# Pair products by quarters of a chunk: 64x32 matmuls on eight places of the array

### What is the reference?

```python
batch, n_heads, seq, head_dim = (4, 8, 768, 48)
state = np.zeros((B, H, D, D))
for t in range(S):
    cur = np.einsum('bhd,bhe->bhde', u[None] * kt, vt)
    y[:, :, t] = np.einsum('bhd,bhde->bhe', rt, state + cur)
    state = wt[:, :, :, None] * state + np.einsum('bhd,bhe->bhde', kt, vt)
...
# x: 3072 x 384, w_in: 384 x 2048, w_out: 2048 x 384, in both layers
h = x @ w_in
g = np.where(h >= 1, h, np.where(h <= -1, 0.0, (h + 1) ** 2 / 4))      # layer 1
g = np.where(h > 0.0, h, np.exp(np.minimum(h, 0.0)) - 1.0)             # layer 2
y = g @ w_out
```

### What was edited?

Pair stages 0 and 2, and levels 1 to 4 of the groups that go level by level, are made by quarters of a chunk (32 steps). Each matmul has 32 weight columns and half as many moving columns, and writes 32 partitions; there are eight of them in place of four for each head pair and chunk. The products between two quarters, which the masks leave out, are no longer made. The counts of the semaphore g_filled follow. The first nine idle matmuls go to three banks in turn.

```diff
@@ count and choice
         def filled_after(k, g, stage):
-            return count_after(lambda i, s: 4, k, g, stage)
+            return count_after(lambda i, s: 8 if by_quarters(s) else 4, k, g, stage)
+
+        def by_quarters(stage):
+            what, l = stage
+            return 4 * 2 ** l <= QUARTER if what == "pair" else 1 <= l <= NL - 3
@@ levels, pair_products
+                        if by_quarters(("level", l)):
+                            for q in range(4):
+                                qs = slice(q * QUARTER, (q + 1) * QUARTER)
+                                first = j * PAD + q % 2 * (QUARTER // 2)
+                                out = product_banks(k, g, l)[qs, a, first:first + QUARTER // 2]
+                                last = mm(out.rearrange("p (n m) -> p n m", m=m), keys[:, qs],
+                                          odd_steps_of_quarter(g, l, a, j, q))
+                                if j == GP - 1:
+                                    last.then_inc(g_filled[g], 1)
+                            continue
@@ double levels, adjacent_and_ahead_products
+                width = QUARTER if by_quarters(stage) else HALF
+                n = width // (4 * m)
                 for j in range(GP):
                     for a in range(2):
-                        for h in range(2):
-                            keys = k_[g][a * PAD:(a + 1) * PAD, j * CH + h * HALF:j * CH + (h + 1) * HALF]
-                            out = work_banks[h * HALF:(h + 1) * HALF, 2 * a + j // 4, j % 4 * P:j % 4 * P + 3 * HALF // 2]
-                            last = mm(out.rearrange("p (two n t) -> p two n t", two=2, t=3 * m), keys,
-                                      steps_and_ahead(g, m, a, j, h))
+                        for part in range(CH // width):
+                            steps = slice(part * width, (part + 1) * width)
+                            keys = k_[g][a * PAD:(a + 1) * PAD, j * CH:(j + 1) * CH][:, steps]
+                            out = work_banks[steps, 2 * a + j // 4, j % 4 * P:j % 4 * P + 3 * HALF // 2]
+                            first = part * n % (HALF // (4 * m))
+                            last = mm(out.rearrange("p (two n t) -> p two n t", two=2, t=3 * m)[:, :, first:first + n, :], keys,
+                                      steps_and_ahead(g, m, a, j, part, width))
@@ idle matmuls
-            def keep_busy(n):
-                for _ in range(n):
-                    mm(up_bank[1][:, :], idle_work[:, 0:P], idle_work)
+            def keep_busy(n, outs=(up_bank[1],)):
+                for i in range(n):
+                    mm(outs[i % len(outs)], idle_work[:, 0:P], idle_work)
-            keep_busy(9)
+            keep_busy(9, (down_bank[0], down_bank[1], up_bank[1]))
```

More of the change, by code:

```diff
@@ L40 @@
 HALF = CH // 2
+QUARTER = CH // 4
 PAD = 64
@@ L428, in odd_steps, with odd_steps_of_quarter @@
             return steps.rearrange("p (n two m) -> p n two m", two=2, m=2 ** l)[:, :, 1, :]
+        def odd_steps_of_quarter(g, l, a, j, q):
+            steps = r_[g][a * PAD:(a + 1) * PAD, j * CH + q * QUARTER:j * CH + (q + 1) * QUARTER]
+            return steps.rearrange("p (n two m) -> p n two m", two=2, m=2 ** l)[:, :, 1, :]
         def blocks_of(buf, g, m, first, n, step=1):
@@ L443, in single_decays, with steps_and_ahead @@
             return bass.AP(b.tensor, b.offset + first * m, [b.ap[0], [4 * m, NR // (4 * m)]])
-        def steps_and_ahead(g, m, a, j, h):
-            b = r_[g][a * PAD:(a + 1) * PAD, j * CH + h * HALF + m:j * CH + (h + 1) * HALF]
-            return bass.AP(b.tensor, b.offset, [b.ap[0], [ahead[g].offset - r_[g].offset, 2], [4 * m, HALF // (4 * m)], [1, 3 * m]])
+        def steps_and_ahead(g, m, a, j, part, width):
+            b = r_[g][a * PAD:(a + 1) * PAD, j * CH + part * width + m:j * CH + (part + 1) * width]
+            return bass.AP(b.tensor, b.offset, [b.ap[0], [ahead[g].offset - r_[g].offset, 2], [4 * m, width // (4 * m)], [1, 3 * m]])
         def last_level(k, g, parity):
```

### What did one profiled run look like?

How to read it: one execution, slowest core, us unless ns; L and a number is a source line. 1 busy time by engine, 2 the same in 40 slices (tenths; PEclk the granted TensorE clock), 3 DMA queues, 4 the chain that set the end, 5 groups by cost and what they waited for, 6 DMA issues and landing times.

```text
span 984.7 us, 22361 instructions
## 1 busy us (share of the span) xinstructions
PE 974.6 (99%) x9722; PEld 799.1 (81%) x9722; DVE 589.2 (60%) x919; ACT 502.6 (51%) x896; POOL 48.7 (5%) x44
## 2 busy tenths in 40 slices
PE   8999999999999999999999999999999999999998
PEld 6899997888788888888888888888888888888886
DVE  6888878898888788877444545334334334333332
ACT  3665555454554535453556766445445544544444
POOL 6930000000000000000000000000000000000000
PEclk9999999999999999999999999999999999999999
DMA  8732312202220221112050100000100000000000
GB/s 313 247 118 88 116 71 93 83 17 81 98 82 2 103 80 78 69 47 98 1 193 33 33 33 0 33 33 1 33 33 33 32 1 33 33 1 0 33 1 33
DMA packets 24833, 61.67 MB, mean 63 GB/s; under 512 B 2464, under 2 KB 7200, under 8 KB 24736
## 3 DMA queue, kind: packets, MB, share of 16 engines
q1 hardware_dynamic: 24736, 60.25, 17.3%
HBM read 50.80 MB, written 9.44 MB: 61 GB/s over the span
## 4 chain that ended last, share of the span: by engine, by line
PE 95%; DVE 3%; DMA 1%; issue 1%; ACT 0%; SPq 0%; ACTq 0%; DVEq 0%
PE down_banks L707 42%; PE work_banks L707 29%; PE first_up_bank L707 22%; DVE att L1278 2%; PE work_banks L822 1%; PE work_banks L902 1%; DMA att<-wT_dram 1%; DVE work_banks L1290 0%; DVE att L1260 0%; DVE g_lo L1444 0%; DVE scratch L1468 0%; DVE att L1290 0%; DVE ynat L1406 0%; DVE ynat L1403 0%; DVE att L1339 0%
## 5 line engine op out<-in xcount | busy, mean ns | idle before, releaser
L707 PE MATMUL down_banks<-g_hi,wout_lo 128*128 128x512 f32 (+1 forms) x624 | 244.2, 391 | 0.1
L707 PE MATMUL down_banks<-g_lo,wout_hi 128*128 128x512 f32 (+1 forms) x624 | 235.3, 377 | 0.0
L707 PE MATMUL down_banks<-g_hi,wout_hi 128*128 128x512 f32 (+1 forms) x624 | 235.3, 377 | 0.0
L1444 DVE TENSOR_TENSOR g_lo<-scratch,g_hi 128x512 fp32r<-128x512 f32 (+1 forms) x192 | 128.2, 668 | 109.2 <-ACT g_hi L1027 109.0
L1027 ACT CAST g_hi<-scratch 128x512 fp32r<-128x512 f32 (+1 forms) x192 | 116.0, 604 | 95.9 <-PE down_banks L707 71.4
L1127 ACT ACTIVATE scratch<-first_up_bank,consts 128x512 f32<-128x512 f32 (+1 forms) x88 | 57.2, 650 | 193.3 <-PE first_up_bank L707 109.9
L707 PEld LDWEIGHTS down_banks<-g_hi,wout_lo 128*128 128x128 f32 x624 | 117.3, 188 | 26.6 <-DVE g_lo L1444 0.9
L707 PEld LDWEIGHTS down_banks<-g_hi,wout_hi 128*128 128x128 f32 x624 | 117.3, 188 | 23.4
L707 PEld LDWEIGHTS down_banks<-g_lo,wout_hi 128*128 128x128 f32 x624 | 117.5, 188 | 21.2
L1543 DVE SCALAR_TENSOR_TENSOR scratch<-scratch,work_banks 128x512 f32<-128x512 f32 x72 | 49.6, 688 | 133.4 <-ACT scratch L1199 133.4
L707 PE MATMUL first_up_bank<-x_hi,win_lo 128*128 128x512 f32 (+1 forms) x336 | 128.0, 381 | 0.6 <-ACT second_q L1134 0.3
(11 more groups left out here) (128 smaller groups left out, 1141.3 us busy)
## 6 DMA issues: line engine op xcount, KB each, us to landing
att<-rT_dram SPq DMA_DIRECT2D x12, 512.0 KB, 4.3
att<-kT_dram SPq DMA_DIRECT2D x12, 512.0 KB, 3.5
att<-wT_dram SPq DMA_DIRECT2D x12, 512.0 KB, 5.3
r_nat<-rN_dram SPq DMA_DIRECT2D x12, 384.0 KB, 4.5
k_nat<-kN_dram SPq DMA_DIRECT2D x12, 384.0 KB, 4.4
att<-vN_dram SPq DMA_DIRECT2D x12, 384.0 KB, 5.7
x_dram<-r_nat SPq DMA_DIRECT2D x18, 256.0 KB, 2.3
ynat<-x_dram SPq DMA_DIRECT2D x6, 768.0 KB, 4.2
```

Source lines behind the costliest of these rows:

```text
L707: return nc.tensor.matmul(out, lhsT, rhs, start=start, stop=stop, **kw)
L1444: nc.vector.tensor_tensor(g_of(g_lo, F), sum_of(F), g_of(g_hi, F).bitcast(F32), ALU.subtract).then_inc(glo_ready, 1)
```

### How long did it take before?

| what | value |
|---|---|
| time, median of 3 runs | 988.15 us (987.49 to 988.53) |
| span of the profiled execution | 984.7 us |
| PE busy | 974.6 us (99%), 9722 instructions |
| PEld (weight loads) busy | 799.1 us (81%) |
| DVE busy | 589.2 us (60%) |
| ACT busy | 502.6 us (51%) |
| POOL busy | 48.7 us (5%) |

### What was predicted before the run?

TensorE was taken to bound the kernel; pair stages at -6.0 us and level stages at -0.4 us, with a few tenths perhaps lost waiting for VectorE, were summed to about -5.5 us, giving 982.6 us, range 975 to 989.5.

### What happened to the run time?

The kernel now needs 2.7% more time.

The changed kernel takes 1013.24 us (median of 5 runs, 1009.75 to 1016.09), against 987.49 us of the kernel before (5 runs, 984.73 to 988.53). The ratio is 1.0269, with a 95% interval from 1.0245 to 1.0292: 26 us slower.

The account below looks back on a forecast made before the run.

Parts of the forecast that it names:

- the sum of stage times: Whole kernel: record-priced changes of 14 pair stages (-6.0 us) and 19 level stages (-0.4 us), summed to about -5.5 us.
- TensorE bounds the kernel: Where the change acts: PE ended last for 95% of the span, so TensorE's savings come nearly whole into the end time.
- The places are the limit: Changed stages: cost follows the wider columns at four places; eight places with half the columns would halve a stage or better.
- an estimated 7 ns a record: Changed stages: issue floor of weight load with matmul, at most 8.4 ns; 128 records and latency take 1.12 us.
- Pair stages, 14 x (1.12 - 1.55) = -6.0 us: Levels 0 and 2 of seven groups: each stage falls from 1.55 to 1.12 us, -6.0 us in all.
- Level stages, 19 x (1.12 - 1.14) = -0.4 us: The 19 changed level stages: each goes from 1.14 to 1.12 us, -0.4 us in all.
- few tenths: Where TensorE then waits for VectorE, which works no faster: a few tenths may be lost again.
- The strongest way to the other side: Changed stages: record issue costs 9.5 ns, level stages lose 5.7 us, pair stages win 1.5, end 992.3 us; slower overall 0.15.

### Why was the prediction wrong?

The forecast was 982.6 us, 5.5 us faster; measured were 1013.24 us, 26 us slower. The step that failed is the sum of stage times: it priced a stage by its records and put the supply of instructions at nothing. The main cause of the loss is this missing term: in the first tile TensorE ran out of instructions. Its stream comes in blocks of 256, and the quarter stages use twice as many instructions in about the same time. TensorE stood still 15 times with nothing to wait for that the profile shows, for 17.7 us, against 0.9 us before: 16.8 us of the 26. Behind the stops the granted clock fell from 2.4 to 1.2 GHz, worth 5 to 6 us by an estimate from the windows. The level stages themselves became 2.3 us longer.

That the count is the cause is shown by four kernels. With the level stages alone by quarters the kernel took 1015.82 us, against 985.65 us of the kernel before on that chip. With the same matmuls on the same eight places, but half of the work left out, so that the number of instructions was the old one, it took 983.59 us, and TensorE's stops for issue were 1.2 us in all. With the old matmuls on four places, each issued twice, it took 1015.36 us, and TensorE stopped at three of the first four instructions at which it stopped with the quarters. So it is the number of instructions, and not the eight places. With the pair stages alone by quarters it took 984.96 us, the time of before: there the stages by quarters begin at least 11.6 us apart, with matmuls of 512 columns between them. So the number counts only where it is wanted in a short time.

Point by point:

- TensorE bounds the kernel, so that what it saves or pays comes into the end time: right. The 26 us of its delay in the first tile are found again in the end time.
- The places are the limit, until the issue of a weight load with its matmul binds, at an estimated 7 ns a record: the kind of limit fits what was seen, the size was off. Without the 0.22 us of latency, 128 records took 1.04 us in a level stage (1.26 us), 8.1 ns each, and 1.16 us in a pair stage (1.38 us), 9.1 ns each. The Trainium skill, "TensorEngine Tiling (Array Packing)", section "Instruction Overhead", puts some 60 cycles on each matmul; at 2.4 GHz that would be 25 ns, an estimate. The trace has a third of that with matmuls on separate places, and the measurement decides.
- Pair stages, 14 x (1.12 - 1.55) = -6.0 us: the term was too large. They took 1.38 us, so 14 x (1.38 - 1.55) = -2.4 us. The trace has 1.74 us of it over 12 stages, the timed runs none that they can tell.
- Level stages, 19 x (1.12 - 1.14) = -0.4 us: they took 1.26 us, so 19 x 0.12 = +2.3 us. The stages alone were thus worth nothing, before any stop.
- The sum: -6.0 and -0.4 us are -6.4 us, and the "few tenths" for waits on VectorE had to be 0.9 us to make it -5.5 us.
- The strongest way to the other side, a fixed price of 9.5 ns for each record, gave 992.3 us. It had instructions in view, but as a price for each within the stage. The loss came in pieces of up to 3.73 us between blocks, and no row of a single stage shows such a price. The trace of the kernel before does hold a hint that was not read: TensorE stops for issue there too, for 0.89 us at 37.77 us, between matmuls of one group. The Trainium skill, "Runtime: NRT & Kernel Launch", section "Instruction fetch mechanics", calls the cost of going from one block to the next mostly hidden. In the kernel before, with 0.9 us of such stops, and in the later chunks the traces agree; in the first tile by quarters, with 17.7 us, they do not, and the measurement decides.

What stays open is why the stops differ in length. Those of the first 30 us (1.80, 1.29, 1.47 and 3.73 us) and the one of 2.29 us at 168.44 us lie where the DMA engines are busy to 0.88 and more, which suggests that the blocks queue behind the data. But the stops at 58.40 and 63.51 us took 1.58 and 1.27 us with the DMA engines busy to 0.01 and less, so a queue behind data can't be the whole cause. No run here moved a data transfer out of the way. Nor were the other banks of the first nine idle matmuls tested alone: with the pair stages alone they stood in the kernel too, and it took the time of before.

### What carries over to other kernels?

Before cutting matmuls into smaller ones, count the instructions of the densest stretch as well as the time of a stage. Here stages of 128 weight loads and 128 matmuls cost nothing where they began 11.6 us or more apart, and 26 us where many of them began 3 to 7 us apart. Stops for issue that fall in the middle of a stage, at a constant count of instructions from each other, are the sign. Doubling an instruction without changing its shape is a cheap way to ask for the same stop.

### What did the runs show of the hardware?

- In two kernels TensorE stops at the same instruction of the stream though the instructions differ: behind 12 matmuls of level 2 both with 64x32 tiles at eight places and with 64x64 tiles at four. From one stop to the next the changed kernel issued some 128 matmuls with their weight loads (125 to 128 in the single gaps), or a multiple of that.
- After its stops TensorE went on at 14.11, 19.31, 23.70 and 29.35 us, so that in this stretch a block came every 4.4 to 5.7 us. From 110 to 160 us, with the DMA engines busy to 0.19, the changed kernel issued 1501 matmuls and 1502 weight loads, a block each 4.3 us, and was busy for 48.04 of the 50 us.
- A matmul record of f32 with 32 weight columns and 16 moving columns cost 8.1 ns over eight places, and 8.0 ns where only half as many were issued (64 in 0.73 us, less 0.22 us of latency). One with 32 moving columns on four places had 8.4 ns. So in these kernels eight places give almost nothing over four at this size, and a stage by quarters pays only where the moving columns are many, as the 96 of the pair stages.
- Behind the stops of 1.27 and 2.29 us the granted clock was still 1.00 when TensorE went on (at 64.78 and 170.73 us). It was 0.50 from 66 to 69 us and from 172 to 174 us, with TensorE fully busy. So such a stop costs more than its length.
